# Three rounded products replaced by one plain float32 product in two column halves

**Trace summary.** How to read it: one execution, slowest core, us unless ns; L and a number is a source line. 1 busy time by engine, 2 the same in 40 slices (tenths; PEclk the granted TensorE clock), 3 DMA queues, 4 the chain that set the end, 5 groups by cost and what they waited for, 6 DMA issues and landing times.

```text
span 1305.5 us, 32438 instructions
## 1 busy us (share of the span) xinstructions
PE 1160.0 (89%) x13156; PEld 987.0 (76%) x13156; DVE 883.4 (68%) x1848; ACT 565.2 (43%) x1152; POOL 670.8 (51%) x458
## 2 busy tenths in 40 slices
PE   6777887899789997999799997999899998879998
PEld 4545556777679986888689986887789987659997
DVE  7999998977697689877387689966588440012210
ACT  5676765555443345555343345554542231111112
POOL 5978785877663347665563347664852130010023
PEclk9899876899899988999999988999999998999999
DMA  3664337599434362999434362998234378964421
GB/s 121 245 194 146 127 101 283 210 390 389 151 135 153 127 219 73 368 367 339 135 136 156 126 219 71 350 353 295 82 118 150 130 280 294 390 212 170 162 73 33
DMA packets 127200, 263.48 MB, mean 202 GB/s; under 512 B 8823, under 2 KB 25591, under 8 KB 126784
## 3 DMA queue, kind: packets, MB, share of 16 engines
q1 hardware_dynamic: 118240, 245.42, 53.4%
q0 software_dynamic: 3520, 11.52, 2.5%
q10 hardware_dynamic: 5280, 4.33, 1.1%
HBM read 233.33 MB, written 31.07 MB: 203 GB/s over the span
## 4 chain that ended last, share of the span: by engine, by line
PE 60%; issue 15%; DVE 10%; DMA 7%; POOL 4%; ACT 3%; SPq 0%; ACTq 0%; DVEq 0%; POOLq 0%
PE pA L1267 8%; PE pC L1279 8%; DVE wk L954 4%; PE psTU L1204 4%; PE psTU L1188 3%; DMA e<-in_w 3%; PE psS L1179 3%; DVE m L945 2%; PE pC L1330 2%; PE pD L1330 2%; PE pD L1331 2%; PE pC L1332 2%; PE pC L1331 2%; PE pD L1332 2%; PE pA L1330 2%
## 5 line engine op out<-in xcount | busy, mean ns | idle before, releaser
L591 POOL TENSOR_SCALAR sc<-sc,m 128x576 f32<-128x576 f32 x144 | 249.3, 1731 | 231.1 <-DVE m L945 156.3
L945 DVE MAX8 m<-wk 128x8 f32<-128x576 f32 x432 | 309.4, 743 | 0.1
L954 DVE MATCH_REPLACE8 wk<-m,wk 128x576 f32<-128x576 f32 x288 | 213.1, 740 | 0.0
L593 POOL TENSOR_TENSOR ex<-sc,ex 128x576 f32<-128x576 f32 x144 | 205.0, 1424 | 12.0
L1188 PE MATMUL psTU<-cs,ex 128*128 128x128 f32 x720 | 113.7, 292 | 58.3 <-POOL ex L593 55.9
L945 DVE MAX8 m<-sc 128x8 f32<-128x576 f32 x144 | 108.2, 751 | 75.4 <-ACT sc L674 74.8
L1188 PEld LDWEIGHTS psTU<-cs,ex 128*128 128x128 f32 x720 | 91.2, 150 | 89.1 <-POOL ex L593 74.6
L623 POOL TENSOR_TENSOR al<-a,ah 128x512 fp32r<-128x512 f32 x48 | 62.6, 1305 | 182.5 <-ACT ah L798 182.5
L685 ACT ACTIVATE pT<-psTU 128x640 f32<-128x640 f32 x144 | 101.5, 705 | 117.0 <-PE psTU L1188 114.3
L674 ACT ACTIVATE sc<-psS 128x576 f32<-128x576 f32 x144 | 93.7, 651 | 112.2 <-POOL ex L593 80.7
L1204 PEld LDWEIGHTS psTU<-vb,pT 128*64 128x64 f32 x2560 | 92.7, 144 | 55.2 <-ACT pT L685 30.9
(11 more groups left out here) (169 smaller groups left out, 2551.8 us busy)
## 6 DMA issues: line engine op xcount, KB each, us to landing
e<-in_w SPq DMA_DIRECT2D x120, 1024.0 KB, 9.0
wh<-wh_scratch SPq DMA_DIRECT2D x48, 512.0 KB, 3.6
wl<-wl_scratch SPq DMA_DIRECT2D x48, 512.0 KB, 4.6
more<-in_w SPq DMA_DIRECT2D x12, 1024.0 KB, 14.7
rq<-in_qx SPq DMA_DIRECT2D x32, 320.0 KB, 4.3
rk<-in_kx SPq DMA_DIRECT2D x32, 288.0 KB, 4.4
wh_scratch<-wh SPq DMA_DIRECT2D x12, 512.0 KB, 2.7
wl_scratch<-wl SPq DMA_DIRECT2D x12, 512.0 KB, 4.2
```

The costliest lines, as they stand in the source:

```text
L591: nc.gpsimd.tensor_scalar(sc[n % SB][:, :], sc[n % SB][:, :], m8[n % SB][:, TOPK - 1:TOPK], None, ALU.is_ge).then_inc(mask_ready, 1)
L593: nc.gpsimd.tensor_tensor(ex[n % 2][:, 0:S], sc[n % SB][:, :], ex[n % 2][:, 0:S], ALU.mult).then_inc(probs_ready, 1)
L945: nc.vector.max(m8[n % SB][:, 8 * r:8 * r + 8], (wk[n % 2] if r else sc[n % SB])[:, :]).then_inc(done, 1)
L954: nc.vector.match_replace(out=wk[n % 2][:, :], in_to_replace=m8[n % SB][:, 8 * r:8 * r + 8], in_values=(wk[n % 2] if r else sc[n % SB])[:, ...
```

**Starting point.**

- time, median of 3 (lowest to highest): 1301.44 us (1298.68 to 1302.87)
- profiled execution, its time: 1307.3 us
- its span: 1305.5 us
- TensorE matmul busy: 1160.0 us (89%)
- VectorE busy: 883.4 us (68%)
- GpSimd busy: 670.8 us (51%)
- ScalarE busy: 565.2 us (43%)
- mean granted TensorE clock: 0.952
- moved by DMA: 263.48 MB

**Computes.**

```python
# attention: q, k, v are 4 x 8 x 576 x 64
scores = scale * q @ k^T
mask = scores >= (32nd largest of the row)
attn = softmax(where(mask, scores, -1e9));  x = attn @ v        # 2304 x 512
# experts: 8 experts, 512 -> 1024 -> 512, one per token
out[do] = x[do] + gate * (relu(x[do] @ w1[e]) @ w2[e])          # do: x @ w_skip > 0
# gated layer: 512 -> 1536 -> 512, all tokens
g = x @ w_gate;  val = x @ w_val
return (g * sigmoid(g) * val) @ w_out
```

**Modification.** Scores, gated layer and down projection take the float32 operands as they are. Each product is two matmuls, each with 64 of the 128 stationary columns, which write to partitions 0 to 63 and 64 to 127 of the bank. All splits go, on every engine, with their buffers, semaphores, scratch tensors and the windows' matmuls by the negative identity. The gated weights come straight from HBM, rearranged on the host so that gate and value of one block come in one transfer of 512 KB (before: two of 512 KB), into four buffers in place of two pairs; w_out is loaded once beside the first chunk. Q and K lie on 64 partitions. A tile that spans two heads takes four score matmuls in place of eight.

```diff
@@ scores
-                heads = (0, 1) if p == MID else (int(p > MID),)
                 for a in range(2):
                     keys = slice(a * (S // 2), (a + 1) * (S // 2))
-                    for i in heads:
-                        col = S - D if p == MID else (p - (MID + 1) * i) * P
-                        nc.tensor.matmul(psS[:, a, 0:S // 2], qs[i][:, col:col + P], kh[i][:, keys], start=i == heads[0], stop=False)
-                        last = nc.tensor.matmul(psS[:, a, 0:S // 2], qs[i][:, col:col + P], kl[i][:, keys], start=False, stop=i == heads[-1])
+                    for i in range(2):
+                        h, col = (i, S - D) if p == MID else (int(p > MID), (p - (MID + 1) * (p > MID)) * P + D * i)
+                        last = nc.tensor.matmul(psS[D * i:D * i + D, a, 0:S // 2], qs[h][:, col:col + D], ks[h][:, keys], start=True, stop=True)
@@ unit
                     for c in range(DC):
-                        nc.tensor.matmul(bank[:, 0:NB], wh[par][:, g, c, :], xh[:, c, tok], start=c == 0, stop=False)
-                        nc.tensor.matmul(bank[:, 0:NB], wh[par][:, g, c, :], xl[:, c, tok], start=False, stop=False)
-                        last = nc.tensor.matmul(bank[:, 0:NB], wl[par][:, g, c, :], xh[:, c, tok], start=False, stop=c == DC - 1)
+                        for i in range(2):
+                            last = nc.tensor.matmul(bank[64 * i:64 * i + 64, 0:NB], gw[fc % GW][:, g, c, 64 * i:64 * i + 64], xT[:, c, tok],
+                                                    start=c == 0, stop=c == DC - 1)
@@ down
-                    pe.wait_ge(a_lo, n + 1)
+                    if t == 0:
+                        pe.wait_ge(a_ready, UNITS * m + 2 * PF * (s + 1))
...
-                    nc.tensor.matmul(o, hi, woh[:, fc, :], start=fc == 0, stop=False)
-                    nc.tensor.matmul(o, hi, wol[:, fc, :], start=False, stop=False)
-                    last = nc.tensor.matmul(o, lo, woh[:, fc, :], start=False, stop=fc == FC - 1)
+                    for i in range(2):
+                        last = nc.tensor.matmul(o[64 * i:64 * i + 64, :], a32[:, fc, col + 64 * i:col + 64 * i + 64], wos[:, fc, :],
+                                                start=fc == 0, stop=fc == FC - 1)
@@ gv: loads of the gated weights
-                if fc < 2:
+                if fc < GW:
                     sp.wait_ge(x2_ready, NT * (m + 1))
                 else:
-                    sp.wait_ge(v_ready, UNITS * m + 2 * fc - 2)
-                sp.dma_start(wh[par][:, :, :, :].rearrange("p a b c -> p (a b c)").bitcast(F32), whd[fc]).then_inc(w_in[par], 16)
-                sp.dma_start(wl[par][:, :, :, :].rearrange("p a b c -> p (a b c)").bitcast(F32), wld[fc]).then_inc(w_in[par], 16)
+                    sp.wait_ge(v_ready, UNITS * m + 2 * (fc - GW) + 2)
+                sp.dma_start(gw[fc % GW][:, :, :, :], wgv[fc]).then_inc(w_in[fc % GW], 16)
@@ removed: q_round, q_upper, k_round, q_rest, k_rest, split_round, split_rest, split_diff, split_store, ahi, alo, x_lo
```

More of the change, by code:

```diff
@@ L43 @@
 PAIR_TILES = 2 * NT - 1
-QW = S + D
 HEADS = 2 * CH * HP
 SB = 4
-PREP = FC + FC // 2
 RING = 5
 TAIL_RING = RING + 4
+GW = 4
 HW = DC * FE // 2
@@ L59 @@
 PAIRS = NE // 2
-WO_AT = range(W_EXP, W_EXP + FC, 2)
 C_ID = 0
@@ L68 @@
 C_HIGH = C_LOW + NE
-C_NEG = C_HIGH + NE
-C_N = C_NEG + P
+C_N = C_HIGH + NE
 def wait(eng, sem, n):
@@ L117, in downs_at, with build @@
     return [k for k, at in enumerate(DOWN_AT[m % 2]) if at == w]
-def splits_at(m, w):
-    return [k for k, at in enumerate((0, 1) + DOWN_AT[m % 2][:-2]) if at == w]
-def build(nc, qx, kx, vx, w9, w1, w2, wg, wv, wo, cst, tri, out):
+def build(nc, qx, kx, vx, w9, w1, w2, wgv, wo, cst, tri, out):
     ctx = ExitStack()
@@ L152, in build @@
             more.append(sb("more1", [P, HW], F32, r))
[L153 to L157, removed]
+        qs = [sb(f"qs{i}", [D, S]) for i in range(2)]
+        ks = [sb(f"ks{i}", [D, S]) for i in range(2)]
         vb = [sb(f"vb{i}", [P, KC, 2, D + 1]) for i in range(2)]
@@ L196, in build @@
         tabs = [sb(f"tab{m}", [1, XT + 1], I32) for m in range(CH)]
-        woh = sb("woh", [P, FC, DM], F32R)
-        wol = sb("wol", [P, FC, DM], F32R)
+        wos = sb("wos", [P, FC, DM])
         a32 = sb("a32", [P, FC, TOK + LAST])
[L201 to L204, removed]
         osb = sb("osb", [P, DM])
-        with ExitStack() as r:
-            wr = [sb(f"wr{i}", [P, 2, DC, P], F32, r) for i in range(2)]
         with ExitStack() as r:
@@ L212, in build @@
         with ExitStack() as r:
-            xh = sb("xh", [P, DC, TOK], F32R, r)
-            xl = sb("xl", [P, DC, TOK], F32R, r)
+            xT = sb("xT", [P, DC, TOK], F32, r)
             with ExitStack() as r2:
                 yg = [sb(f"yg{t}", [P, DM], F32, r2) for t in range(NT)]
-            wh = [sb(f"wh{i}", [P, 2, DC, P], F32R, r) for i in range(2)]
-            wl = [sb(f"wl{i}", [P, 2, DC, P], F32R, r) for i in range(2)]
+            gw = [sb(f"gw{i}", [P, 2, DC, P], F32, r) for i in range(GW)]
             th = [sb(f"th{i}", [P, NB], F32, r) for i in range(2)]
@@ L250, in build @@
         scratch_zeroed = sem("scratch_zeroed")
-        q_in = sem("q_in")
-        k_in = [sem(f"k_in{i}") for i in range(2)]
+        qk_in = [sem(f"qk_in{i}") for i in range(2)]
         v_in = [sem(f"v_in{i}") for i in range(2)]
[L254 to L258, removed]
         scores_ready = sem("scores_ready")
@@ L271, in build @@
         out_copied = sem("out_copied")
[L273 to L277, removed]
+        wo_in = sem("wo_in")
         rden_ready = sem("rden_ready")
@@ L294, in build @@
         x2_T = sem("x2_T")
-        xh_ready = sem("xh_ready")
-        xl_ready = sem("xl_ready")
-        w_in = [sem(f"w_in{i}") for i in range(2)]
+        x2_Tc = sem("x2_Tc")
+        w_in = [sem(f"w_in{i}") for i in range(GW)]
         g_ready = sem("g_ready")
@@ L363, in head @@
                     sp.wait_ge(scores_ready, (g // 2 - 1) * VT + (VT if g % 2 else MID + 1))
-                sp.dma_start(rk[g % 2][:, :], kx[g]).then_inc(k_in[g % 2], 16)
-                wait(sp, q_lo, g)
-                sp.dma_start(rq[:, :], qx[g]).then_inc(q_in, 16)
+                sp.dma_start(ks[g % 2][:, :], kx[g]).then_inc(qk_in[g % 2], 16)
+                sp.dma_start(qs[g % 2][:, :], qx[g]).then_inc(qk_in[g % 2], 16)
             def values(v):
@@ L373, in _ @@
             w2e = w2.rearrange("e (c p) f -> e p c f", p=P)
[L375 to L389, removed]
             def first_half(e, r):
@@ L460, in beside @@
                     if m == 0:
[L461 to L465, removed]
+                        sp.wait_ge(const_ok, 2)
                     for k in range(RING):
@@ L473, in beside @@
                     tokens(m, 1)
-                if m == 0 and w - 1 in WO_AT[:-2]:
-                    raw(FC + WO_AT.index(w - 1) + 2)
                 if W_EXP <= w < W_LATE:
@@ L489, in beside @@
                 if w == W_X:
-                    gv(m, 0)
-                    gv(m, 1)
+                    for fc in range(GW):
+                        gv(m, fc)
                 for u in units_at(w - 1):
-                    if u % 2 and u // 2 + 2 < FC:
-                        gv(m, u // 2 + 2)
+                    if u % 2 and u // 2 + GW < FC:
+                        gv(m, u // 2 + GW)
             def tail():
@@ L514, in tail @@
                 store(m - 1, 2)
-                gv(m, 0)
-                gv(m, 1)
+                for fc in range(GW):
+                    gv(m, fc)
                 store(m - 1, 3)
-                for fc in range(2, FC):
+                for fc in range(GW, FC):
                     gv(m, fc)
@@ L543, in _ @@
                             head(2 * v + 1)
[L544 to L549, removed]
+                    if c:
                         beside(c, w)
+                    elif w % 6 == 5:
+                        f = slice(w // 6 * 2, w // 6 * 2 + 2)
+                        sp.dma_start(wos[:, f, :], wo.rearrange("(c p) d -> p c d", p=P)[:, f, :]).then_inc(wo_in, 16)
             tail()
@@ L617, in gather @@
                     pool.indirect_dma_start(yg[t][:, :], None, ys, bass.IndirectOffsetOnAxis(ap=slot[:, t:t + 1], axis=0)).then_inc(gathered[t], 16)
[L619 to L623, removed]
             def beside(c, w):
                 m = c - 1
[L627 to L631, removed]
                 if w == W_PLACE + 1:
@@ L640, in tail @@
                 m = CH - 1
-                for k in range(4):
-                    alo(m - 1, k)
                 scatter(m, range(NT))
-                pool.wait_ge(a_lo, part0(m - 1) + 7)
-                alo(m - 1, 7)
-                alo(m - 1, 8)
                 gather(m, range(NT))
-                pool.wait_ge(a_lo, part0(m))
-                for k in range(THIRDS * down_tiles(m)):
-                    alo(m, k)
             for c in range(CH):
@@ L654, in _ @@
                     n = c * WIN + w
```

(132 more changed lines are left out.)

72 lines of the change are left out of this document (1 added, 71 removed).

**Predicted.** TensorE was taken to bound the units windows. Savings of 65 us in windows, 27 and about 5 in the tail, 14 and about 10 in down products and some 5 from splits sum to 126 us: 1176 us, range 1140 to 1212.

**Effect.** New time over old: 1.106, so slower.

The kernel after takes 1440.48 us (median of 4, 1426.24 to 1446.59) where the kernel before takes 1300.06 us: ratio 1.106, 95% interval 1.098 to 1.115. It is 139 us slower. Its profiled execution has a span of 1441.5 us (before 1305.5).

A forecast was written before the change was run, and what follows sets the result against it.

The forecast's parts named there:

- the price of a half: Units and down projection: a half about 127 ns at 288 columns, 254 a product instead of 400; down products two of about 225.
- The units of the gated layer: Units of eight products fall from 3.2 to 2.0 us, saving 65 us in the windows and 27 us in the tail.
- A window of units: Window of three units, chunks after the first: from 11.5 to 8.8 us, next to VectorE's 8.0 us.
- The down products: Down projection: three matmuls of 227 ns become two of about 225; last 60 products save 14 us, others about 10.
- The scores: Score matmuls: claimed to gain little, with no size given.
- The first chunk: First chunk: nothing comes from it, since VectorE's search sets the pace there.
- The prediction's own way to the other side: Units, downs, scores: halves do not overlap, costing 254 and 450 ns; about 130 us would show, 1430 us; slower had chance 0.04.
- units windows: Windows with gated-layer units: bound by TensorE, busy 39.4 of 40 us, while VectorE has 27.8 us.
- the expert stages: Expert stages: nothing gained, since DMA moves 391 GB/s at a full share there.
- 5 for each of the two: About 5 us in the tail from half the weight bytes with four buffers; some 5 us from vanished splits in the chains.

**Why the prediction was wrong.**

The forecast was 1176 us, range 1140 to 1212, with 0.94 for faster. Measured: 1440.48 us, against 1300.06 us before.

**The main cause: a plain float32 product costs more of TensorE than three rounded ones (type float32r).** For 128 rows, 128 stationary and 288 moving columns it takes 485 ns against about 400 ns, and for 512 moving columns 858 ns against 683 ns. TensorE was busy 89% before and sets the time in the gated layer and in the tail's down projection, so the difference shows in the time of the kernel. With three float32r matmuls a product put back in these two layers alone the kernel took 1353.07 us: 87 of the 139 us.

**The step that failed: the price of a half.** The prediction took the price of a matmul with 64 stationary columns from the expert code of the kernel before, which multiplies in the same way: 32 matmuls of 256 columns in 3.60 us, 113 ns each. But 32 was the number of records, and a plain float32 matmul has two. The code of one expert's second layer issues 16 matmuls, so a half costs 225 ns and a product 450 ns. With this alone the forecast turns: at 288 columns some 500 ns a product instead of 254, against 400 for the three rounded ones, and slower by about 0.1 us x 768 in the units. The count could have been seen: the first layer's piece in the same chain said x128 where its loops make 64 matmuls, while the float32r lines had as many records as the code has matmuls.

**Sums that followed from it.** The units of the gated layer were forecast to save 65 us in the windows and 27 in the tail. A group of four products went from 1.6 to 1.94 us instead of to 1.0, so that 192 groups cost some 65 us. A window of units grew from 11.5 to 14.3 us where 8.8 was forecast. (One term of the sum is slightly off, without weight in the outcome: a window's three units would save 24 x 146 ns = 3.5 us, not 3.4.) The down products were forecast to save 24 us; the last 60 took 51.51 us in place of 41.

**The scores,** of which the prediction said that they gain little, lost: a tile takes 1.12 us in place of 0.72. No run put them back alone, but the profiled executions can be compared in parts, cut where ScalarE starts to take the 36th of the 144 score tiles out of its bank (us):

| | before | after | after, dummy matmuls beside the first chunk | after, gated layer and down projection rounded | the same, scores rounded (but in tiles of two heads) and dummy matmuls too |
|---|---|---|---|---|---|
| up to the 36th score tile | 170.4 | 195.3 | 170.1 | 195.2 | 212.2 (42 of it a wait that only this kernel has) |
| from there to the end | 1135.1 | 1246.3 | 1245.1 | 1155.5 | 1125.4 |

Behind the first chunk the price of the products makes 1246.3 - 1155.5 = 91 us (87 by the medians) and that of the scores 1155.5 - 1125.4 = 30 us. What else the change took away (splits on the other engines, half of the weight bytes) gave back 1135.1 - 1125.4 = 10 us. With 25 us in the first chunk these are the 136 us between the two spans, 1305.5 and 1441.5. Each column is one execution, and executions of the kernel after lie between 1426 and 1447 us, so the 30 and the 10 are estimates.

**The first chunk.** The prediction put its change at nothing, since VectorE's search sets the pace there. This step failed too, by a second cause, independent of the first. The change removed matmuls from this stretch (the split's own), and TensorE then ran it at half speed: score matmuls had records of 684 ns where they have 403 ns later, and the windows went from 4.82 to 5.52 us, 25 us over 36 windows. With dummy matmuls added beside this chunk alone the kernel took 1412.05 us, 28 us less. The profile's granted clock says 1.00 for this stretch, but score matmuls in a stretch with 0.50 on record (266 to 270 us) have the same 684 ns: they ran at the lower of the clock's two levels, 1.2 GHz. The Trainium skill, "TensorE: Matmul & The Clock Gate", section "What's actually happening", says that the lower level is the default and activity lifts it; the traces agree, with 684 ns without and 403 ns with the dummy matmuls.

**The prediction's own way to the other side** was that the halves do not overlap, so that a half costs 254 and 450 ns and the kernel takes 1430 us. It came near in time and in price (243 and 429 ns, half of what a pair takes), but its mechanism is not what happens. The halves do overlap: with all halves sent to the left 64 columns the group of a bank took 3.40 us in place of 1.94, and the kernel 1882.22 us. The Trainium skill, "TensorEngine Tiling (Array Packing)", section "Key Properties", says that tiles can load and multiply in parallel; here the trace agrees, with that number. What was wrong was the belief that the overlap makes a product cheaper than one matmul of full width: with one 128-column float32 matmul a product the kernel took 1443.94 us, the same. Where it had 130 us for products and scores, they cost about 91 + 30 us; the first chunk, another 25 us, it left out.

**What held:** units windows are bound by TensorE (busy 40.00 of 40 us from 440 to 480 us), the expert stages gained nothing, and the work that left ScalarE, GpSimd and VectorE (107, 168 and 27 us busy) moved the time little: together with the smaller loads about 10 us by the estimate above, and the prediction had 5 for each of the two.

**What to carry to other kernels.**

Before a rate is read from a trace, count the records against the loops of the code: a plain float32 matmul left two records here, a float32r matmul one, and whoever divides by records halves the price. At 288 and 512 moving columns three float32r matmuls (400, 683 ns) beat one plain float32 product (485, 858 ns), whether in two column halves or in one piece; two halves side by side only gain against two halves on one side (1.94 against 3.40 us for four products). And a change that takes matmuls out of a stretch that another engine paces should be checked for TensorE's speed there: ask whether the remaining chain still fits in the window when TensorE's part takes nearly twice as long (scores 2.12 in place of 1.12 us here).

**What the runs showed of the hardware.**

- A stretch can run at TensorE's lower clock while the profile's granted clock shows full. In the kernel after, the rows from 60 to 200 us say

```profile
60.00:200.00 140.00, 119.89 (x821) 74.09 (x821) 124.11 (x255) 61.35 (x125) 80.43 (x52) 1.00 0.13 40
```

  with the clock 1.00 behind the five engines, and the score matmuls take 684 ns in place of 403. The share stands at 1.00 from the start of the execution up to 260 us, and first falls below it in the stretch from 262 to 280 us (0.81). The kernel with the four left halves before the four right ones, whose first chunk has the same code, shows in one execution what such a 1.00 is worth: the same matmuls in three stretches, for which the profile gives 1.00, 1.00 and 0.50 (130 to 150, 152 to 168, 171 to 190 us):

```profile
L965 PE MATMUL psS<-ks,qs x30: 471/684/739, 131.1 to 149.7; 64*64 64x288 f32 x30
L965 PE MATMUL psS<-ks,qs x40: 402/403/454, 152.6 to 167.2; 64*64 64x288 f32 x40
L965 PE MATMUL psS<-ks,qs x30: 681/684/740, 171.3 to 189.9; 64*64 64x288 f32 x30
```

  The first 1.00 is the lower level and the second the full one: before the first change of the clock on record the profile writes 1.00, though the clock is at its lower level. The durations decide. The same execution shows that the level of this stretch is not fixed by its code alone: its 36th score tile is taken at 184.5 us, that of the kernel after at 195.3 us. By its row for 60 to 200 us TensorE was busy 86% of the time in the kernel after, so a high busy share, stretched by the slow clock itself, is no sign of the full clock either.
- The two column halves of the array start matmuls out of the program's order. In the kernel with the four left halves before the four right ones a left half of the next bank began at 1388.92 us, before a right half of the bank ahead of it at 1389.16 us. The Trainium skill, "TensorE: Matmul & The Clock Gate", section "The mechanism", says that matmuls start and end strictly in order; these starts differ from it, and the measurement decides. Ends are modelled in this trace and show nothing on that.
- A change of the shape of the stationary part costs time. With 64 stationary columns the first group after the scores or the transposes takes 2.09 us, all others 1.94. With 128 columns, the shape of the transposes, the group behind the transposes takes 1.94 us, and only that behind the scores, 64 by 64, is longer (2.14). Five transposes take 0.69 to 0.70 us behind units of 64 columns, and 0.55 us behind units of full width. The Trainium skill, "TensorEngine Tiling (Array Packing)", section "Key Properties", says that switching the tiling mode drains the engine; the trace agrees, with about 0.15 us a switch.
